# Two feed-forward layers after pooled attention: the order of units and halves in the second product

## What was changed

TensorE takes the second product one unit at a time, both halves of each, where it took two units for one half and then the same two for the other. The sum `u3` becomes a function of its own. In the first block of the first layer it is put ahead of units 17 and 18 in VectorE's list, with the output block made from it (quarter 3) at units 19 and 20, and some low parts of the weight forms (`parts_at`) are put at other units. Elsewhere VectorE's list is as it was.

```diff
         def parts_at(layer, r):
-            steps = ((8, 9, 10, 11, 13, 14, 16, 17, 18, 19, 20, 20, 22, 23, 24, 25) if layer == 0 else
+            steps = ((8, 9, 10, 11, 13, 15, 18, 19, 20, 21, 22, 23, 23, 24, 25, 25) if layer == 0 else
...
             def second_product(layer):
-                for n in range(layer * ALL, (layer + 1) * ALL, 2):
+                for n in range(layer * ALL, (layer + 1) * ALL):
                     for m in range(2):
                         block_unit(n, m)
-                        block_unit(n + 1, m)
...
+            def block_u3(s, m):
+                dve.wait_ge(m_done[m], s * UNITS + 16)
+                vec.tensor_tensor(u3_b[m][:, :], yb_ps[m][:, 0:H], p1_b[m][:, :], ALU.add).then_inc(u3_taken, 1)
+
             def block_evict(s, q_, m):
...
                 if q_ == 3:
-                    vec.tensor_tensor(u3_[:, :], yb_ps[m][:, 0:H], p1_[:, :], ALU.add).then_inc(u3_taken, 1)
+                    if s:
+                        block_u3(s, m)
                     dve.wait_ge(u3_taken, 2 * s + m + 1)
...
+                    if layer == 0 and r in (17, 18):
+                        block_u3(0, r - 17)
                     if r + 2 < ALL and unit(n + 2)[2] in ((2, 4) if layer and r + 2 < UNITS else (1, 2, 3, 4)):
                         block_sum(n + 2)
                     if layer == 0 and r == 13:
                         block_evict(0, 2, 0)
                     s, q_ = divmod(n // 4 - 1, 7)
                     due_now = r >= 6 and n % 4 in (2, 3) and 2 <= q_ <= 5
-                    if due_now and (16 if layer == 0 else 0) <= r < 20:
+                    if layer and due_now and r < 20:
                         block_evict(s, q_, n % 4 - 2)
+                    if layer == 0 and r in (19, 20):
+                        block_evict(0, 3, r - 19)
                     if r < ALL:
                         block_low(n)
```

## The program it belongs to

```python
def _moe_ref(x, w_in, w_out):          # x: 4608 x 512, w_in: 512 x 2048, w_out: 2048 x 512
    h = x @ w_in
    g = np.where(h >= 1, h, np.where(h <= -1, 0.0, (h + 1) ** 2 / 4))
    return g @ w_out

def _moe2_ref(x, w_in, w_out):
    r = np.maximum(x @ w_in, 0.0)
    return (r * r) @ w_out

x = attention(q, k, v)                 # keys and values pooled by 8
return _moe2_ref(_moe_ref(x, ...), ...)
```

## Where the time went without the edit

| | |
|---|---|
| measured time, median of 3 | 1558.77 us |
| profiled execution, its own time | 1560.08 us |
| profiled execution, span | 1557.9 us |
| TensorE matmul busy | 1546.8 us (99%), 9054 matmuls |
| VectorE busy | 1159.4 us (74%) |
| ScalarE busy | 887.4 us (57%) |
| granted TensorE clock | 1.0 |
| second product (L1038), idle before its matmuls | 2.0 us, of which 1.9 behind the sum `u3` (L1600) |

### One profiled run, no edit

One profiled execution on the slowest core, in us unless ns is written; L12 is line 12 of the kernel. 1 busy time (PEld: TensorE's weight loads), 2 busy tenths in 40 slices (PEclk: granted clock), 3 DMA queues, 4 the chain that ended last, 5 costly groups with the idle time before them and its releaser, 6 DMA issues.

```text
span 1557.9 us, 25726 instructions
## 1 busy us (share of the span) xinstructions
PE 1546.8 (99%) x9054; PEld 1527.6 (98%) x9054; DVE 1159.4 (74%) x1879; ACT 887.4 (57%) x1734; POOL 287.6 (18%) x392
## 2 busy tenths in 40 slices
PE   9999999999999999999999999999999999999999
PEld 7999999999999999999999999999999999999999
DVE  7677777667878986876877867667667986876874
ACT  6877787787878643443444654344356643443442
POOL 7767574830403000000000000100100000000000
PEclk9999999999999999999999999999999999999999
DMA  8487777867458645245244553553558645245331
GB/s 286 134 277 234 247 259 249 297 233 244 172 171 286 197 149 188 85 135 188 88 161 154 200 187 135 178 201 138 179 190 281 209 139 190 91 130 186 90 114 41
DMA packets 183039, 284.82 MB, mean 183 GB/s; under 512 B 17536, under 2 KB 158848, under 8 KB 182912
## 3 DMA queue, kind: packets, MB, share of 16 engines
q1 hardware_dynamic: 182912, 283.19, 54.6%
HBM read 168.82 MB, written 114.29 MB: 182 GB/s over the span
## 4 chain that ended last, share of the span: by engine, by line
PE 88%; DVE 4%; ACT 4%; issue 2%; SPq 1%; DMA 1%; DVEq 0%; ACTq 0%
PE bank L1038 43%; PE bank L1061 26%; PE bank L903 14%; PE bank L857 2%; DVE gf L1588 1%; PE bank L870 1%; DMA g_dram<-c_st 1%; ACT prob L1125 1%; PE bank L892 1%; PE bank L895 1%; PE bank L893 1%; PE bank L894 1%; DVE b L1581 0%; SPq L460 0%; ACT g_st L1263 0%
## 5 line engine op out<-in xcount | busy, mean ns | idle before, releaser
L1038 PE MATMUL bank<-gf,f_hi 128*128 128x384 f32 x2688 | 682.3, 334 | 2.0 <-DVE u_b L1600 1.9
L1038 PEld LDWEIGHTS bank<-gf,f_hi 128*128 128x128 f32 x2688 | 484.9, 188 | 3.4 <-DVE u_b L1600 3.0
L1061 PE MATMUL bank<-xf,w_hi 128*128 128x384 f32 x1792 | 455.4, 334 | 0.3
L1038 PE MATMUL bank<-gf,f_lo 128*128 128x384 f32 x1344 | 448.9, 334 | 0.0
L1204 ACT ACTIVATE gf<-b 128x768 fp32r<-128x768 f32 x336 | 278.3, 845 | 263.7 <-PE bank L1038 165.7
L1588 DVE TENSOR_TENSOR gf<-b,gf 128x768 fp32r<-128x768 f32 x336 | 314.8, 952 | 42.1 <-ACT gf L1204 42.1
L1061 PEld LDWEIGHTS bank<-xf,w_hi 128*128 128x128 f32 x1792 | 323.1, 188 | 1.9 <-DVE u L1739 0.5
L1061 PE MATMUL bank<-xf,w_lo 128*128 128x384 f32 x896 | 299.4, 334 | 0.0
L1038 PEld LDWEIGHTS bank<-gf,f_lo 128*128 128x128 f32 x1344 | 252.3, 188 | 0.0
L1581 DVE TENSOR_TENSOR b<-b,b 128x768 f32<-128x768 f32 x192 | 182.3, 952 | 0.0
L903 PE MATMUL bank<-x_hi,wi_hi 128*128 128x384 f32 x496 | 168.7, 340 | 0.5 <-DVE g_st L1673 0.5
(11 more groups left out here) (123 smaller groups left out, 1749.2 us busy)
## 6 DMA issues: line engine op xcount, KB each, us to landing
b<-g_dram SPq DMA_DIRECT2D x192, 384.0 KB, 4.4
g_dram<-c_st SPq DMA_DIRECT2D x256, 192.0 KB, 1.9
g_dram<-g_st SPq DMA_DIRECT2D x128, 192.0 KB, 3.6
s_dram<-su_s SPq DMA_DIRECT2D x24, 512.0 KB, 3.7
k_raw<-k SPq DMA_DIRECT2D x32, 288.0 KB, 4.5
q_sb<-q SPq DMA_DIRECT2D x48, 192.0 KB, 3.6
y_dram<-o_st SPq DMA_DIRECT2D x48, 192.0 KB, 1.9
x_raw<-y_dram SPq DMA_DIRECT2D x24, 384.0 KB, 4.9
```

The costliest lines, as they stand in the source:

```text
L1038: last = mm(dst[:, 0:H], w[:, 2 * i + kt, cols], x[:, half, kt, :], start=q_ < 3 and i == 0 and kt == 0 and h == 0, stop=q_ >= 4 and i == ...
L1061: last = mm(dst[:, 0:H], w[:, form, cols], x[:, half, kt, :], start=i < 3 and kt == 0 and h == 0, stop=i >= 4 and kt == 1 and h == 2, skip ...
```

## Expected

The prediction took TensorE to bound the kernel. A loss of 1.37 us a block, 15 us over eleven blocks, less 1 us gained in the first block, gave +14 us: 1573 us, between 1566 and 1577.

## Measured

Slower: a run takes 1.2% more time than it did.

The changed kernel takes 1578.17 us (median of 4 runs, 1577.77 to 1579.14) against 1559.06 us for the kernel before: 19.1 us more, a ratio of 1.0122 with a 95% interval of 1.011 to 1.0134. The profiled execution took 1577.77 us, its span is 1575.9 us, and the granted TensorE clock is 1.0 as before.

The account below looks back on a forecast made before the run.

Parts of the forecast that it names:

- TensorE bounds the kernel, so what it waits is lost.: Whole kernel: TensorE is busy 1546.8 us of 1557.9 us, so an added wait lengthens the run by nearly as much.
- The second sum starts 2.21 us after the first, since VectorE's list stays.: Quarter 2 of most blocks: a subtraction and a low part stay between VectorE's two sums; in quarter 3 2.08 us.
- From a sum's start to the next matmul pass 0.61 us.: Bank hand-over in the second product: TensorE's next matmul starts 0.61 us after VectorE's sum starts.
- The first sum starts at about T - 1.0: End of quarter 2: second sum at T + 1.2, matmul at T + 1.8 instead of T + 1.04, 0.78 us lost.
- 0.59 us for quarter 3 "in the same way".: End of quarter 3 in a block: TensorE loses about 0.59 us, making 1.37 us a block with quarter 2.
- Eleven blocks alike.: Second product: VectorE's order stays in eleven blocks, each losing 1.37 us, 15 us in all.
- About 1 us gained in the first block.: First block: earlier sums return at most the 1.70 us wait and a small one; VectorE now waits for quarter 3.
- The sum.: Whole kernel: 15 us lost over eleven blocks and 1 us gained in the first give +14 us.
- The other side, 1556.9 us if VectorE's work slid ahead of the sums.: VectorE's in-between work slides ahead, TensorE waits nowhere, only the first block's waits go: 1556.9 us; chance of faster 0.10.

## Afterwards

### Why the prediction was right in its mechanism and short in its size

The main cause, shown by two runs: at the end of quarters 2 and 3 of a block, the sum of the second output half comes too late from VectorE, and TensorE loses 1.05 us and 0.81 us. With units in pairs only around these two hand-overs (from the second block on), the kernel took 1556.8 us instead of 1578.2 us. With the new order of units kept, but both halves' sums side by side in VectorE's list, it took 1559.1 us. Both runs keep the moved sums of the first block; with these and pairs everywhere it took 1555.2 us. The 3.9 us by which the second run lies above that are 1.3 us in the first block and 2.5 us in two blocks where the first sum comes late too. Neither the order of units as such nor VectorE's total work makes more than a small part of the 19.1 us.

- **TensorE bounds the kernel, so what it waits is lost.** Right. Its idle time at the second product rose from 2.0 to 16.5 us, and the two stretches of that product became 20.2 us longer, with the same work done.
- **The second sum starts 2.21 us after the first, since VectorE's list stays.** Right, to the hundredth: 1356.59 and 1358.80 us. In quarter 3 it was 1.93 us, not 2.08 us, because the second sum no longer waits for its half, as it did for about 0.15 us before.
- **From a sum's start to the next matmul pass 0.61 us.** Right: 0.60 and 0.61 us.
- **"The first sum starts at about T - 1.0", T being the end of the quarter.** This step failed, and with it the size of the loss. It let a half be finished one half unit, 1.04 us, before T. But matmuls start every 0.17 us and a single one lasts 0.33 us (its end is modelled), and the sum can only start after the end of the half's last one. That matmul starts at 1356.21 us, and the sum starts at 1356.59 us, 0.38 us later and 0.2 us after the other half's first matmul. With T = 1357.43 us, the start of the next quarter, that is T - 0.84. The stop at quarter 2 is 0.94 us instead of 0.78 us, at quarter 3 0.70 us instead of 0.59 us. The trace before had this number too: the sum at 1345.00 us starts 0.37 us after its half's last matmul:

```profile
1344.63 0.33 PE L1038 MATMUL bank<-gf,f_lo 128*128 128x384 f32 x1
```

- **0.59 us for quarter 3 "in the same way".** The terms given do not make it: with 2.08 us in place of 2.21 us the loss is 0.78 - 0.13 = 0.65 us. Measured, the first sum came later than assumed (T - 0.78) and the second followed it sooner (1.93 us), which together make the 0.70 us.
- **What follows a wait was left out.** After each stop the next two matmuls take 0.11 us longer (0.46 us to the next start, not 0.35 us); what causes this stays open. Stops and this together: 1.86 us a block, not 1.37 us.
- **Eleven blocks alike.** Ten were; the last block of the first layer lost 2.7 us, as a token sum of the next layer stands between its two sums.
- **About 1 us gained in the first block.** Right in size: its losses fell from 2.8 to 1.8 us. The moved sums alone, with units in pairs, gain more: 1555.2 us.
- **The sum.** 15 us of loss should have been 10 x 1.86 + 2.7 = 21.3 us. Of the 6.2 us that were short, 3.0 us lie in the length of the stops, 2.4 us in what follows them and 0.9 us in the one block that differs. Less 1.0 us, that is +20.3 us against +19.1 us measured. The range ended at 1577 us, 1.2 us short.
- **The other side, 1556.9 us if VectorE's work slid ahead of the sums.** It does not slide: VectorE works in the order of its list. Put ahead in the list, it gave 1559.1 us. The Trainium skill, "PSUM — Partial Sum Buffer", section "Engine vs sequencer instructions", says that VectorE's queue is strictly first in, first out; the trace agrees, as VectorE waits 2.26 us for the first half and runs the subtraction and the low part only behind that sum, though they ran ahead of it without a wait once the list had them there.

On the failed step the Trainium skill has a figure: "TensorE: Matmul & The Clock Gate", section "Single matmul latency", gives a latency of (398 + N) / 2.4 ns at full clock for a single bf16 matmul of N columns, an estimate of 326 ns if it is carried over to the 384 columns here. The trace agrees only roughly: its 334 ns a matmul end at a modelled time, but the sum's start 0.37 us after the half's last matmul, where matmuls follow each other in 0.173 us, leaves room for such a latency.

### What to carry to other kernels

Where two halves take turns on an engine, the finer turn halves both the time to take a half's result out and the time until its bank is wanted; look up what the taking engine's list has between the two results, and put that work ahead of the first one, into its wait, rather than between them. Here that took 19.1 us off. Where a list is reordered, check the blocks with extra work in them one by one: there the first sum can then come late, as it did in two blocks here for 2.5 us.

When a wait is to be costed, a result is there at the end of the last matmul, not one pitch after its start: here the sum started 0.37 us behind that start, where the pitch is 0.17 us. Idle time in the profile of these overlapping matmuls is 0.16 us less than the loss; count from start to start.

### What the runs showed of the hardware beyond what was expected

- The two matmuls after a wait of TensorE take 0.46 us from start to start of what follows them, about 0.11 us more than in the stream (0.35 us), nearly the same whether the idle time is 0.5 or 1.6 us. Why is not shown.
- Changing the bank after every six matmuls instead of twelve costs nothing that can be measured: six matmuls take 1.04 us from start to start in both orders.
